# Attention with a relative-position bias and a mixture of experts: GpSimd makes some of the relu sets of the bias stage

## The edit

GpSimd makes one set in each odd group from 3 to 33: set 3, which was ScalarE's, in groups 5, 11, 17, 23 and 29; set 2, which was VectorE's, in the 11 others. TensorE waits for the three makers by their own semaphores. GpSimd runs the sets ahead of its first work for attention.

```diff
-def steps_through(g):
-
-    return (GS - 1) * (g + 1) + max(0, g + 1 - (GROUPS - ALONE))
-
+def maker(g, c):
+
+    if g >= GROUPS - ALONE:
+        return "dve"
+    if g >= NHID and g % 2 and c == (GS - 1 if g % 6 == 5 else GS - 2):
+        return "pool"
+    return "act" if c == GS - 1 else "dve"
+
+
+def made_through(g, engine):
+
+    return sum(maker(x, c) == engine for x in range(g + 1) for c in range(GS))
...
             for g in range(GROUPS):
-                pe.wait_ge(hid_done[0], steps_through(g))
-                if g < GROUPS - ALONE:
-                    pe.wait_ge(hid_done[1], g + 1)
+                pe.wait_ge(hid_done[0], made_through(g, "dve"))
+                if any(maker(g, c) == "act" for c in range(GS)):
+                    pe.wait_ge(hid_done[1], made_through(g, "act"))
+                if any(maker(g, c) == "pool" for c in range(GS)):
+                    pe.wait_ge(hid_done[2], made_through(g, "pool"))
...
-                for c in range(GS if g >= GROUPS - ALONE else GS - 1):
+                for c in [c for c in range(GS) if maker(g, c) == "dve"]:
...
-                if g + 2 < GROUPS - ALONE:
+                if maker(g + 2, GS - 1) == "act":
                     hidden(g + 2)
...
             pool.wait_ge(p_loaded, 32)
             pool.wait_ge(tri_loaded, 16)
+            pool.wait_ge(rw_done, 2)
+            for g in range(GROUPS):
+                for c in range(GS):
+                    if maker(g, c) == "pool":
+                        pool.wait_ge(bmm_done, g - NHID + 1)
+                        at = WIDE - S - first_row(g, c)
+                        nc.gpsimd.tensor_scalar(hid[g % NHID][c], rw[:, at:at + S],
+                                                step_scalar(g, c), 0.0, ALU.add, ALU.max)\
+                            .then_inc(hid_done[2], 1)
```

More of the change, by code:

```diff
@@ L360, in build @@
         rw_done = sem("rw_done")
-        hid_done = [sem("hid_done_dve"), sem("hid_done_act")]
+        hid_done = [sem("hid_done_dve"), sem("hid_done_act"), sem("hid_done_pool")]
         bmm_done = sem("bmm_done")
```

## The program it belongs to

```python
# attention: B, H, S, D = 4, 8, 576, 64; hidden = 32
rel = (pos[:, None] - pos[None, :]).astype(np.float32)
x = (np.log1p(np.abs(rel)) / np.log1p(np.maximum(pos[:, None], 1.0)))[..., None]
h = np.maximum(x @ w1 + b1, 0.0)          # (S, S, 32): the relu sets
bias = h @ w2                             # (S, S, H)
scores = scale * np.matmul(q, k.transpose(0, 1, 3, 2)) + bias.transpose(2, 0, 1)[None]
attn = softmax(scores)
x = np.matmul(attn, v)                    # then (B * S, H * D)
# mixture of experts: N, D, E, F = 2304, 512, 8, 1024; noisy top 2 of 8 experts
out[mask] += top2_w[mask, k, None] * (np.maximum(x[mask] @ w1[e], 0.0) @ w2[e])
```

## Baseline

| | before |
|---|---|
| median of 3 runs | 777.74 us |
| profiled execution, its own time | 776.22 us |
| its span in the trace | 774.0 us |
| TensorE, VectorE, ScalarE, GpSimd busy over the span | 742.0, 507.9, 393.6, 389.2 us |
| relu sets on VectorE, first 110 us | 110, 47.7 us busy |
| relu sets on ScalarE, first 110 us | 34, 26.9 us busy |
| evictions of the bias groups on ScalarE, first 110 us | 36, 27.4 us busy |
| granted TensorE clock, mean | 0.992 |

### One profiled run, no edit

The page is one execution under the profiler, slowest core; times in us unless marked ns, Lnnn a source line. Parts: engine busy times, 40 slices in busy tenths (PEclk is TensorE's granted clock), DMA queues, the critical chain, the costliest instruction groups (busy, mean ns, idle before and its releaser), DMA issues.

```text
span 774.0 us, 18731 instructions
## 1 busy us (share of the span) xinstructions
PE 742.0 (96%) x6538; PEld 602.0 (78%) x6538; DVE 507.9 (66%) x1258; ACT 393.6 (51%) x844; POOL 389.2 (50%) x440
## 2 busy tenths in 40 slices
PE   5797999999999999999999999999999999999995
PEld 2345777777677666888898998998998988988984
DVE  6998898898899798895538347347266265274210
ACT  5997888888888787514324133233232242242200
POOL 0008999899899785026633334334424423423412
PEclk9998999999999999999999999999999999999998
DMA  7876443353353365309865754845835925934223
GB/s 164 213 229 173 114 137 103 104 169 104 106 163 105 90 178 195 92 3 275 209 206 103 167 175 95 199 128 107 243 83 95 285 54 104 264 80 70 43 28 41
DMA packets 70248, 106.37 MB, mean 137 GB/s; under 512 B 15904, under 2 KB 40224, under 8 KB 70176
## 3 DMA queue, kind: packets, MB, share of 16 engines
q1 hardware_dynamic: 58880, 82.42, 37.0%
q0 software_dynamic: 10720, 22.72, 15.7%
q10 hardware_dynamic: 576, 0.29, 0.2%
HBM read 66.38 MB, written 20.53 MB: 112 GB/s over the span
## 4 chain that ended last, share of the span: by engine, by line
PE 81%; DVE 4%; DMA 3%; issue 2%; ACT 1%; POOL 0%; POOLq 0%; DVEq 0%; ACTq 0%
PE ps L822 27%; PE po L839 25%; PE po L734 11%; PE ps L652 9%; PE pt L679 6%; DMA out_rows<-ys,iscat 3%; PE pt L693 1%; PE pt L666 1%; ACT work L1429 1%; DVE ohlo L1126 1%; DVE ns L1002 1%; DMA xg<-x_rows,rowi 0%; DMA xg<-x_rows,igath 0%; DVE hT L1159 0%; DVE wlo L1034 0%
## 5 line engine op out<-in xcount | busy, mean ns | idle before, releaser
L839 PE MATMUL po<-whi,hT 128*128 128x512 f32 (+1 forms) x640 | 157.1, 395 | 0.1
L822 PE MATMUL ps<-xT,whi 128*128 128x310 f32 (+1 forms) x960 | 156.6, 304 | 0.2 <-ACT xT L1564 0.2
L1706 POOL DMA_INDIRECT out_rows<-ys,iscat x35 | 66.1, 1888 | 166.1 <-DMA out_rows<-ys,iscat 98.4
L822 PEld LDWEIGHTS ps<-xT,whi 128*128 128x128 f32 x960 | 142.0, 189 | 1.1 <-issue 0.4
L839 PEld LDWEIGHTS po<-whi,hT 128*128 128x128 f32 (+1 forms) x640 | 119.6, 188 | 27.5 <-DVE hT L1159 0.6
L1333 DVE SCALAR_TENSOR_TENSOR hT<-ps,hT 128x310 fp32r<-128x310 f32 x112 | 53.9, 481 | 131.7 <-ACT hT L1582 131.7
L1582 ACT ACTIVATE hT<-ps 128x310 fp32r<-128x310 f32 x112 | 48.2, 430 | 162.5 <-PE ps L822 162.5
L1651 POOL TENSOR_SCALAR work<-work,rcp 128x576 f32<-128x576 f32 (+1 forms) x160 | 117.6, 744 | 20.2 <-DVE rcp L1015 19.3
L1002 DVE CUSTOM_DVE_ANT_0 ns<-ps,slab 128x576 f32<-128x576 f32 (+1 forms) x160 | 119.8, 750 | 7.6 <-PE ps L652 6.0
L1429 ACT ACTIVATE work<-ns,nmax 128x576 f32<-128x576 f32 (+1 forms) x160 | 123.1, 770 | 2.7 <-DVE nmax L1002 2.6
L734 PE MATMUL po<-work,vs 128*64 128x288 f32 x640 | 98.2, 421 | 0.1
(11 more groups left out here) (185 smaller groups left out, 1060.2 us busy)
## 6 DMA issues: line engine op xcount, KB each, us to landing
wraw<-in_mw SPq DMA_DIRECT2D x40, 512.0 KB, 9.2
wraw<-in_mw SPq DMA_DIRECT2D x96, 128.0 KB, 4.4
slab<-work SPq DMA_DIRECT2D x33, 288.0 KB, 3.7
qraw<-in_qT SPq DMA_DIRECT2D x64, 144.0 KB, 2.8
xgb<-xg SPq DMA_DIRECT2D x120, 64.0 KB
vs<-in_v SPq DMA_DIRECT2D x32, 160.0 KB, 2.5
out_rows<-zeros SPq DMA_DIRECT2D x32, 152.0 KB
kraw<-in_kT SPq DMA_DIRECT2D x64, 72.0 KB, 2.4
```

The lines of the kernel that those rows point to most:

```text
L822: mm = nc.tensor.matmul(ps[n % 4 // 2][:, n % 2, 0:w], w1s[i][pw][:, c, f * P:(f + 1) * P], x[px][:, c, :], start=j == 0 and c == 0, stop= ...
L839: mm = nc.tensor.matmul(po[0:m, (i + t) % 2, :], hT[px][:, at:at + m], w2s[i][pw][:, c, :], start=j == 0 and c == 0, stop=j == 2 and c == ...
L1706: nc.gpsimd.indirect_dma_start(out=out, out_offset=bass.IndirectOffsetOnAxis(ap=index, axis=0), in_=ys[i][:, :], in_offset=None, compute_o ...
```

## Measured

The edit cost 0.9% of the run time.

The kernel after takes 783.64 us (median of 6 runs, 783.25 to 788.70) against 777.73 us for the kernel before (6 runs, 776.21 to 778.81). The ratio is 1.009, with a 95% interval of 1.0063 to 1.0117: slower by about 5.9 us. The profiled execution took 783.28 us, with a span of 781.4 us (774.0 before), a difference of 7.4 us.

The account below looks back on a forecast made before the run. VectorE was taken to bound the bias stage: 11.7 us occupied by GpSimd's sets less 4.8 freed gives about 6.9 us, about 6 with edge overlap, on 777.73 us: forecast 783.7 us, range 775.5 to 788.5.

Parts of the forecast that it names:

- VectorE sets the pace of the stage and has no idle time: Bias stage: three VectorE relu sets take 1.30 us a group, the next group's TensorE work waits, and all growth passes on.
- GpSimd takes about 0.73 us for a set: Bias stage: GpSimd needs about 0.73 us per relu set, 2.19 us for three, which alone would fit easily.
- The two engines take turns, so 16 sets occupy VectorE for 16 x 0.73 = 11.7 us: Bias stage: GpSimd's sets take 11.7 us of VectorE's time and free 4.8, so the stage grows by about 6.9 us.
- Some overlap at the edges takes the sum from 6.9 to 6 us: Bias stage: VectorE and GpSimd overlap slightly, so the growth is about 6 us instead of about 6.9.
- Side by side, the change would give 774.5 us: Bias stage, rival: both engines run together, ScalarE bounds 31 groups at 1.18 us, about 3.3 us less; faster by over 0.3%: 0.14.

## Afterwards

### Why the prediction was right, and where not

The main cause: for each relu set that GpSimd makes, VectorE, which sets the pace of the bias stage, is held up twice for about 0.4 us. VectorE gave 11 sets away (4.8 us less) and lost 13.5 us to holds, against 1.7 us of waits before: 13.5 - 4.8 - 1.7 = 7.0 us, which is what the start of attention moved, from 59.43 to 66.43 us. With the same 16 GpSimd instructions as extra work that nothing waits for, the kernel before rose from 777.25 to 788.63 us; with the 16 sets made by nobody, the kernel after fell from 783.64 to 776.40 us.

- Forecast 783.7 us, measured 783.64 us (1.009, 1.0063 to 1.0117). That they agree to 0.1 us is luck. Two errors of about 1.8 us in the sum offset each other, and the step from 6.9 to 6 us met the 5.9 us between the two medians, while the traces have attention start 7.0 us later (the profiled execution of before was the fastest of its six, 776.22 us).
- *VectorE sets the pace of the stage and has no idle time.* The pace held, the second half nearly: before, VectorE waited three times, 1.7 us in all. After, it waited for nothing from 13 to 64 us, and the stage's 7.0 us passed on whole.
- *GpSimd takes about 0.73 us for a set.* This step failed: it took 2.62 us. The duration was read from an instruction of the same name and size, but with mult and mult; alone, GpSimd takes 0.74 us for that and 2.22 us for add and max.
- *The two engines take turns, so 16 sets occupy VectorE for 16 x 0.73 = 11.7 us.* The mechanism is shown, the term was mis-sized and its form was wrong: VectorE isn't shut out for the length of the GpSimd instruction (16 x 2.62 would be 42 us), it lost 13.5 us, 0.84 us a set in two holds, and made sets at full pace between them. The holds look like GpSimd's reading at the start and its writing at the end; that is inferred from where they fall.
- *Some overlap at the edges takes the sum from 6.9 to 6 us.* Not seen: the stage grew by 7.0 us. What offset the larger hold was the 1.7 us that VectorE had waited before, which the sum had left out.
- *Side by side, the change would give 774.5 us.* This bound was too good. With the sets left out altogether the kernel took 776.40 us against 777.25, ratio 0.9994 (0.9979 to 1.0010), while ScalarE's waits for the transfers out of the four eviction buffers rose from 2.8 to 5.6 us and TensorE's waits for ScalarE's sets from 0.7 to 5.3 us. The sum looked at the engines' times and not at the transfers, which kept the DMA engines busy for a share of 0.79 between 38 and 42 us before. So even at no cost on VectorE, this change had almost nothing to win; that the transfers are what stood in the way is read from the waits and not tested.
- The Trainium skill, "SBUF — State Buffer", section "Who interferes with whom", has VectorE in a two-port mode and GpSimd contend, with the later one fully blocked for the whole instruction of the other. The traces agree that they contend, both ways (a GpSimd instruction lasted 9.63 us beside 22 VectorE sets back to back, 0.74 us alone); they differ on the length, since VectorE started five sets within one GpSimd instruction of 2.97 us, two of them held, and here the measurement decides.
- "VectorE: DVE Perf Modes" of the Trainium skill, section "Mode 2×_2P — use both read ports for one tensor", asks for an outermost dimension that is even, or odd and equal for input and output. That agrees with a run here: sets of 575 elements kept the fast pace (507 ns, against 508 ns for sets of 576). It doesn't agree with another as it was written, whose output of 5 rows of 115 beside an input of 575 is odd and unequal, and which took 507 ns too; whether the five rows, which lie end to end, reached the chip as one isn't shown.

### What to carry to other kernels

An idle engine isn't free help: before giving GpSimd a part of work that VectorE does from SBUF to SBUF at its fast pace, look for a stretch where both run, and count what VectorE loses beside what it is spared (here 0.84 us lost for each set moved, and 0.43 us spared where the set had been VectorE's). Take the duration of the new instruction from one with the same operations, not only the same name and size. And ask what bounds the stage next: leave the moved work out in one run, and see whether there is anything to win.

### What the runs showed of the hardware that wasn't expected

- GpSimd's tensor-scalar instruction over 128 x 576 fp32 took 2.22 us alone with add and max, and 0.74 us with mult and mult.
- Beside VectorE's sets at 0.43 us, the first took 2.62 us (the median of 16) and held two of them by 0.4 to 0.5 us each; the second took 0.75 to 1.32 us and held one.
- A VectorE cast of 24 elements took 1.28 us and ended 0.04 us behind a GpSimd instruction; one of 36 elements took 0.18 us with GpSimd idle.
- A GpSimd instruction that takes 0.74 us alone lasted 9.63 us in one case, beside 22 VectorE sets back to back, and ended only after they had; 14 like it beside a busy VectorE took at most 1.32 us.
- Taking 16 of 144 sets away from VectorE and ScalarE, and giving them to nobody, left the stage about as long as it was: attention started at 59.26 us in place of 59.43 us.
